# Where the second layer's gate products are folded, one row buffer or two, and padding products ahead of layer one

### What does this kernel compute?

```python
a_t = exp(8 * sigmoid(r_gate) * log(clip(sigmoid(a_param), 1e-6, 1 - 1e-6)))
x_gated = sqrt(max(1 - a_t * a_t, 1e-6)) * sigmoid(i_gate) * x
for t in range(S): h = a_t[:, t] * h + x_gated[:, t]; y[:, t] = h   # B=2, S=5056, D=256
# first experts: N=10112, E=8, F=1024, cap = N // E
order = argsort(-(y @ w_gate).flatten())   # a pair is passed over if the token is taken or the expert is full
z[mask] = relu(y[mask] @ w1[e]) @ w2[e]    # for each expert e, mask = assigned == e
# second experts
logits = (z / (|z| + 1e-6)) @ (emb / (|emb| + 1e-6)).T / tau
e = argmax(logits); gate_w = softmax(logits)[e]
out[mask] = gate_w * (relu(z[mask] @ w1_2[e]) @ w2_2[e])
```

### What was edited?

The folds are taken out of the search rounds (`AFTER_ROUND` no longer grows) and three, two and four steps stand behind the turns, the masks and the pools; the last three stand behind the last turn, and none is left among ranks and picks. A product step now takes two turned parts at once: the embeddings are the weights, in a zero-padded tile `en_wide` that puts expert i's products into rows 8i to 8i+7, and 512 columns of turned `w2` stream through; all experts add up in two PSUM banks. There are 32 turn steps and 16 product steps, and at the end one ACT copy, eight small turns and one more ACT copy bring the sums into `w2en`; DVE's copies (`fold_keep`) are gone. The scan uses two row buffers in turn, `w2room` and `w1room` (the first `w1` load now waits for the last store). `keep_busy(20, 3)` and `keep_busy(40, 3)` put 20 products of 512 columns before the picks and 40 behind them.

```diff
...
         hidl = sb("hidl", [P, FC, BLOCK], F32R)
-        w1st = sb("w1st", [P, HB, F], F32)
         RW = P + E
+        w1room = sb("w1room", [P, HB * F + SUB * D2], F32)
+        w1st = w1room[:, 0:HB * F].rearrange("p (h f) -> p h f", f=F)
+        xrow = w1room[:, HB * F:].rearrange("p (s d) -> p s d", d=D2)
+        assert CHUNK * HB * RW <= HB * F + SUB * D2
         w2room = sb("w2room", [P, max(FC * D, CHUNK * HB * RW)], F32)
         w2st = w2room[:, 0:FC * D].rearrange("p (c d) -> p c d", d=D)
-        xrow = sb("xrow", [P, SUB, D2], F32)
         yrow = sb("yrow", [P, 2, SUB, D2], F32)
...
         th_i = parts["th"].rearrange("p (b c) -> p b c", b=2)
-        rowbuf = w2room[:, 0:CHUNK * HB * RW].rearrange("p (t h c) -> p t h c", h=HB, c=RW)
-        row_logits = [rowbuf[:, :, 0, 0:E], rowbuf[:, :, 1, P:RW]]
-        stored_rows = w2room[:, 0:CHUNK * HB * RW].rearrange("p (t c) -> p t c", c=HB * RW)[:, :, E:E + D]
-        assert NS % 2 == 0 and LAST_TILES * HB * RW <= HB * CW
-        last_rows = parts["q"][:, HB * CW - LAST_TILES * HB * RW:HB * CW]
-        last_rowbuf = last_rows.rearrange("p (t h c) -> p t h c", h=HB, c=RW)
+        assert NS % 2 == 0
+        rows_w = [w2room[:, 0:CHUNK * HB * RW],
+                  w1room[:, 0:CHUNK * HB * RW]]
+        rowbuf = [a.rearrange("p (t h c) -> p t h c", h=HB, c=RW) for a in rows_w]
+        stored_rows = [a.rearrange("p (t c) -> p t c", c=HB * RW)[:, :, E:E + D] for a in rows_w]
+        en_wide = parts["q"][:, HB * CW - HB * E * (E * E + E):HB * CW].rearrange("p (h c) -> p h c", h=HB)
+        en_rows = parts["q"][0:E * E, HB * CW:HB * CW + FC * P]
 
...
         fold_from = [parts["gx"][:, k * HB * CW:k * HB * CW + FC * D].rearrange("p (c d) -> p c d", d=D) for k in range(2)]
-        fold_T = [parts["q"][:, HB * CW + k * 2 * HB * P:HB * CW + (k + 1) * 2 * HB * P].rearrange("p (h k) -> p h k", h=HB)
+        fold_T = [parts["q"][:, HB * CW + k * 4 * HB * P:HB * CW + (k + 1) * 4 * HB * P].rearrange("p (h k) -> p h k", h=HB)
                   for k in range(2)]
...
         FOLDS = E * PARTS
-        FOLD_STEPS = 2 * FOLDS
+        FOLD_STEPS = FOLDS + FOLDS // 2
+        assert PARTS == 4
         at = 2
...
         for k in range(PASSES):
-            AFTER_TURN.append(at + (2 if k > 0 else 0))
-            AFTER_MINE.append(AFTER_TURN[k] + (1 if k > 0 else 2))
-            AFTER_ROUND.append([AFTER_MINE[k] + 2 * (i + 1) for i in range(ROUNDS_OF[k] if k < SEARCHES else 0)])
+            AFTER_TURN.append(at + (3 if k > 0 else 0))
+            AFTER_MINE.append(AFTER_TURN[k] + (2 if k > 0 else 2))
+            AFTER_ROUND.append([AFTER_MINE[k] + 0 * (i + 1) - (i == ROUNDS_OF[k] - 1) * 0
+                                for i in range(ROUNDS_OF[k] if k < SEARCHES else 0)])
             AFTER_POOL.append(AFTER_ROUND[k][-1] if k < SEARCHES else AFTER_MINE[k] + 4)
             at = AFTER_POOL[k]
-        AFTER_RANKS = at + 5
-        AFTER_PICK = [AFTER_RANKS + 1 * (c + 1) for c in range(4)]
-        AFTER_PICK[-1] = FOLD_STEPS
-        assert AFTER_PICK[-2] <= FOLD_STEPS
+        AFTER_LAST = at + 3
+        assert AFTER_LAST <= FOLD_STEPS
 
...
 
-            if n == 0 or (n % 2 and n < FOLD_STEPS - 1):
-                return "turn", (n + 1) // 2
-            return "dots", n // 2 - 1 if n % 2 == 0 else FOLDS - 1
+            if n < 2:
+                return "turn", n
+            m = (n - 2) // 3
+            if n >= FOLD_STEPS - 1 or n % 3 == 0:
+                return "dots", m
+            return "turn", 2 * m + 2 + (n % 3 == 1)
         after_slots = arena.shape[1] - P
...
                 ge = m * E + e
-                if not (isinstance(ge, int) and ge == 0):
+                if isinstance(ge, int) and ge == 0:
+                    sp.wait_ge(rows_stored, 16 * NS)
+                else:
                     sp.wait_ge(wl_done, PIECES * ge - PIECES // 2)
...
 
-            def store_rows(s, tiles):
+            def store_rows(s, par, tiles):
                 if isinstance(s, int) and s == NS - 1:
...
                 pool.dma_start(h_rows[ds(s * CW, tiles * P), :].rearrange("(t p) c -> p t c", p=P),
-                               last_rows.rearrange("p (t c) -> p t c", c=HB * RW)[:, :, E:E + D]
-                               if isinstance(s, int) and s == NS - 1 else stored_rows[:, 0:tiles, :]
-                               ).then_inc(rows_stored, 16)
+                               stored_rows[par][:, 0:tiles, :]).then_inc(rows_stored, 16)
+                wait_alone(pool, (rows_stored, 16 * (s + 1)))
+                pool.sem_inc(rows_freed, 1)
 
...
                 if not (isinstance(s, int) and s == 0):
-                    store_rows(s - 1, CHUNK)
+                    store_rows(s - 1, 1 - par, CHUNK)
 
             pool.memset(yout[:, :, :], 0.0).then_inc(yout_zeroed, 1)
+            pool.sem_inc(rows_freed, 1)
             chunks(pool, stage)
-            store_rows(NS - 1, tiles_of[-1])
-
-            pool.wait_ge(rows_stored, 16 * NS)
+            pool.wait_ge(input_done, NS - 1)
+            pool.memset(en_wide, 0.0).then_inc(en_cleared, 1)
+            store_rows(NS - 1, 1, tiles_of[-1])
 
...
             act.wait_ge(emb_T, 1)
-            act.activation(enT[:, :, :], bank(5)[:, 0:16 * HB].rearrange("p (h c) -> p h c", h=HB)[:, :, 0:E], ACT.Copy
-                           ).then_inc(enT_made, 1)
+            act.wait_ge(en_cleared, 1)
+            act.activation(en_wide.rearrange("p h (x c) -> p h x c", x=E)[:, :, :, 0:E],
+                           bank(5)[:, 0:16 * HB].rearrange("p (h c) -> p h c", h=HB)[:, :, 0:E].unsqueeze(2)
+                           .to_broadcast([P, HB, E, E]), ACT.Copy).then_inc(enT_made, 1)
 
...
                 act.wait_ge(fold_turned, j + 1)
-                if j >= 2:
-                    act.wait_ge(fold_used, j - 1)
-                act.activation(fold_T[j % 2], bank(2 + j % 2).rearrange("p (h k) -> p h k", h=HB), ACT.Copy
-                               ).then_inc(fold_copied, 1)
+                if j >= 4:
+                    act.wait_ge(fold_used, j // 2 - 1)
+                act.activation(fold_T[j // 2 % 2][:, :, j % 2 * 2 * P:(j % 2 + 1) * 2 * P],
+                               bank(2 + j % 2).rearrange("p (h k) -> p h k", h=HB), ACT.Copy).then_inc(fold_copied, 1)
 
...
                 if k < SEARCHES + 2:
-                    if k == SEARCHES + 1:
-                        act.wait_ge(fold_kept, 1)
-                    high_part(0, 0, 2 * (k - SEARCHES), True)
-                    high_part(0, 0, 2 * (k - SEARCHES) + 1, True)
+                    high_part(0, 0, 2 * (k - SEARCHES))
+                    high_part(0, 0, 2 * (k - SEARCHES) + 1)
+            fold_copies(FOLD_STEPS)
+            act.wait_ge(fold_used, FOLDS // 2)
+            act.activation(en_rows, ps[0:E * E, 4 * 512:4 * 512 + FC * P], ACT.Copy).then_inc(en_summed, 1)
+            act.wait_ge(en_turned, 1)
+            act.activation(w2en.rearrange("p x c e -> p c x e"),
+                           bank(2).rearrange("p (c x e) -> p c x e", c=FC, x=E), ACT.Copy).then_inc(w2en_made, 1)
+            act.wait_ge(w2en_made, 1)
+            act.activation(w2h[:, 0, :, D:D + E], w2en[:, 0, :, :], ACT.Copy).then_inc(en_high, 1)
 
...
             for c in range(len(PICKS)):
-                fold_copies(AFTER_RANKS if c == 0 else AFTER_PICK[c - 1])
                 act.wait_ge(hi_made, c + 1)
...
                                ).then_inc(low_named, 1)
-            fold_copies(FOLD_STEPS)
             x_high(0, 0)
...
             def fold_dots(j):
-                i, c0 = j // PARTS, j % PARTS * 2
+                i = j // 2
                 if j == 0:
                     pe.wait_ge(enT_made, 1)
-                elif j % PARTS == 0 and i > 1:
-                    pe.wait_ge(fold_kept, i - 1)
-                pe.wait_ge(fold_copied, j + 1)
-                for c in range(2):
-                    for hf in range(HB):
-                        mm = pe.matmul(bank(4 + i % 2)[:, (c0 + c) * E:(c0 + c + 1) * E], fold_T[j % 2][:, hf, c * P:(c + 1) * P],
-                                       enT[:, hf, :], start=(hf == 0), stop=(hf == HB - 1))
+                pe.wait_ge(fold_copied, 2 * j + 2)
+                for hf in range(HB):
+                    mm = pe.matmul(bank(4 + j % 2)[0:E * E, :], en_wide[:, hf, i * E * E:(i + 1) * E * E],
+                                   fold_T[j % 2][:, hf, :], start=(i == 0 and hf == 0), stop=(i == E - 1 and hf == HB - 1))
                 mm.then_inc(fold_used, 1)
...
             turn_refused()
+            fold_steps(AFTER_LAST)
 
...
             pe.matmul(bank(7)[:, 0:E + 1], onesb[:, :], found9, start=True, stop=True).then_inc(found_summed, 1)
+            fold_steps(FOLD_STEPS)
             wait_alone(pe, (inexact_set, 1))
...
 
-            fold_steps(AFTER_RANKS)
+            pe.wait_ge(en_summed, 1)
+            for c in range(FC):
```

(70 more changed lines are left out.)

### Where does the old version spend its time?

How to read it: one execution, slowest core, us unless ns; L and a number is a source line. 1 busy time by engine, 2 the same in 40 slices (tenths; PEclk the granted TensorE clock), 3 DMA queues, 4 the chain that set the end, 5 groups by cost and what they waited for, 6 DMA issues and landing times.

```text
span 1324.6 us, 27410 instructions
## 1 busy us (share of the span) xinstructions
PE 1220.4 (92%) x9140; PEld 1166.0 (88%) x9142; DVE 761.0 (57%) x1931; ACT 704.0 (53%) x1202; POOL 375.3 (28%) x522
## 2 busy tenths in 40 slices
PE   4777689778999999999999998999999999999997
PEld 4666678778999999999999996999999999999996
DVE  4888867764666566566666665443444535334332
ACT  6989735124666666576676674343434434334332
POOL 0000000005544444534444432222223222223222
PEclk7989955558999999999999999999999999999999
DMA  6777643203213122212222214431133313111111
GB/s 230 251 282 284 211 156 95 64 1 97 88 57 105 57 93 76 83 65 80 73 81 72 81 33 135 143 107 44 35 108 111 106 44 102 48 48 38 45 42 43
DMA packets 59438, 129.64 MB, mean 98 GB/s; under 512 B 7782, under 2 KB 34671, under 8 KB 59344
## 3 DMA queue, kind: packets, MB, share of 16 engines
q1 hardware_dynamic: 40128, 75.13, 16.9%
q0 software_dynamic: 18224, 53.02, 12.5%
q10 hardware_dynamic: 992, 0.28, 0.1%
HBM read 95.14 MB, written 35.10 MB: 98 GB/s over the span
## 4 chain that ended last, share of the span: by engine, by line
PE 80%; DVE 7%; issue 6%; DMA 5%; ACT 1%; SPq 0%; POOL 0%; DVEq 0%; POOLq 0%; ACTq 0%
PE ps L1135 12%; PE ps L1139 12%; PE ps L1136 12%; PE ps L1174 11%; PE ps L1158 6%; PE ps L1160 6%; PE ps L1159 6%; PE ps L1173 5%; DMA h_rows<-w2room 3%; PE ps L1121 3%; PE ps L1008 2%; PE ps L995 1%; DVE w2room L1364 1%; DVE arena L1354 1%; PE ps L931 1%
## 5 line engine op out<-in xcount | busy, mean ns | idle before, releaser
L1135 PE MATMUL ps<-xTh,w1h 128*128 128x256 f32 x1312 | 375.6, 286 | 4.9 <-issue 3.0
L1139 PE MATMUL ps<-xTl,w1h 128*128 128x256 f32 x1312 | 372.3, 284 | 1.2 <-issue 1.2
L1136 PE MATMUL ps<-xTh,w1l 128*128 128x256 f32 x1312 | 371.7, 283 | 0.0
L1874 DVE SCALAR_TENSOR_TENSOR hidl<-ps,hidh 128x512 fp32r<-128x512 f32 x328 | 225.6, 691 | 224.9 <-ACT hidh L790 223.2
L790 ACT ACTIVATE hidh<-ps 128x512 fp32r<-128x512 f32 x328 | 195.0, 596 | 245.7 <-PE ps L1139 245.7
L1135 PEld LDWEIGHTS ps<-xTh,w1h 128*128 128x128 f32 x1312 | 251.8, 192 | 6.0 <-issue 3.4
L1136 PEld LDWEIGHTS ps<-xTh,w1l 128*128 128x128 f32 x1312 | 252.1, 192 | 1.7
L1139 PEld LDWEIGHTS ps<-xTl,w1h 128*128 128x128 f32 x1312 | 252.0, 192 | 1.8 <-issue 1.6
L1174 PE MATMUL ps<-w2hl,hidh 128*128 128x512 f32 x672 | 239.0, 399 | 1.2 <-DVE hidl L1874 1.2
L1158 PE MATMUL ps<-w2hl,hidh 128*128 128x264 f32 x640 | 185.1, 289 | 0.0
L1160 PE MATMUL ps<-w2hl,hidl 128*128 128x264 f32 x640 | 181.9, 284 | 0.0
(11 more groups left out here) (336 smaller groups left out, 1880.7 us busy)
## 6 DMA issues: line engine op xcount, KB each, us to landing
w1st<-in_moe_w_dram SPq DMA_DIRECT2D x16, 1024.0 KB, 5.3
w2room<-in_moe_w_dram SPq DMA_DIRECT2D x16, 1024.0 KB, 5.7
xrow<-y_rows POOLq DMA_DIRECT2D x43, 258.0 KB, 3.1
arena<-in_r_gate_dram SPq DMA_DIRECT2D x19, 512.0 KB, 4.7
arena<-in_i_gate_dram SPq DMA_DIRECT2D x19, 512.0 KB, 6.0
arena<-in_x_dram SPq DMA_DIRECT2D x19, 512.0 KB, 6.9
h_rows<-w2room POOLq DMA_DIRECT2D x9, 1024.0 KB, 7.5
arena<-in_moe_w_dram SPq DMA_DIRECT2D x8, 1024.0 KB, 5.5
```

The lines of the kernel that those rows point to most:

```text
L1135: pe.matmul(o, wh, xTh[:, hf, :], start=(hf == 0), stop=False)
L1136: pe.matmul(o, wl, xTh[:, hf, :], start=False, stop=False)
L1139: mm = pe.matmul(o, wh, xTl[:, hf, :], start=False, stop=(hf == HB - 1))
L1874: dve.scalar_tensor_tensor(out=hidl[:, 2 * fp:2 * fp + 2, :].rearrange("p c t -> p (c t)"), in0=bank(fp), scalar=0.0, in1=hidh[:, 2 * fp:2 ...
```

### How fast was the old version?

| | |
|---|---|
| time, median of 3 runs | 1326.8 us (1324.82 to 1328.3) |
| profiled execution | 1326.05 us, its span 1324.6 us |
| PE busy | 1220.4 us, 92% of the span |
| PEld busy | 1166.0 us, 88% |
| DVE busy | 761.0 us, 57% |
| ACT busy | 704.0 us, 53% |
| POOL busy | 375.3 us, 28% |

### What was predicted before the run?

It took ACT's busy 13.21 of 14.70 us to limit the scan's chunk, and ACT's counts and hand-overs the rounds. Gains of 5 + 3 + 4 + 2, plus 2 from faster passes, less 2, made 14 us: 1313 us, range 1303 to 1328.

### What happened to the run time?

Faster: a run takes 1.7% less time than it did.

| | before | after |
|---|---|---|
| median | 1327.55 us (1324.82 to 1328.31, 4 runs) | 1304.63 us (1301.12 to 1306.52, 4 runs) |
| ratio | | 0.9828, 95% interval 0.9802 to 0.9854 |
| span of the profiled execution | 1324.6 us | 1303.7 us |
| mean granted clock of TensorE | 0.931 | 0.973 |
| PE, DVE, ACT busy | 1220.4, 761.0, 704.0 us | 1195.7, 759.4, 704.3 us |

What follows compares the result with a forecast made beforehand.

Steps and rivals of the forecast that it cites:

- The scan: Scan chunks: a second row buffer removes DVE's wait for the store; 0.6 us a chunk, 5 us in all.
- The search rounds: Search rounds without fold steps: bound by ACT's two counts and hand-overs, 2.1 us a round; eight rounds give 3 us.
- The wide step and the clock: Folds: a wide step takes 2 us at full clock, 4 us at half; wide products raise the late passes' clock.
- the case that it stays at 0.50: Rival, all passes: clock stays at 0.50, each pass grows some 6 us, 1338 us; slower overall had 0.10.
- The late passes: Four late passes, six turns and three wide steps each: about 9 us hidden behind DVE at full clock; 2 us gained.
- cold steps: First wide steps after the idle search rounds: they stay cold and cost about 2 us.
- Ranks and picks: Rank-and-pick part: two product steps and one turn with its ACT copy leave the chain; some 4 us gained.
- The padding products: Ahead of layer one: they warm the clock, which was 0.84 in its first 15 us; 2 us gained.

### Why was the prediction right in its total, and which terms were not?

I forecast 1313 us, in a range of 1303 to 1328 us, and "faster" with a chance of 0.81. The kernel took 1304.63 us, inside the range but only 1.6 us above its lower end: I had summed up a gain of 14 us, and it was 23 us. The main cause of the outcome is the second row buffer in the scan: the scan ended 11.6 us earlier, more than half of the 20.9 us between the two spans. The row buffers alone, put into the kernel before, took it from 1325.93 to 1311.82 us, and with one buffer put back into the new kernel it took 1315.08 us and the scan ended at 177.75 us, as before (178.02 us).

**The scan: mechanism right, size wrong.** I gave 0.6 us a chunk, 5 us in all, because ACT was busy for 13.21 of a chunk's 14.70 us. The chunk fell from 14.99 to 13.27 us from store to store, 1.7 us. I had read ACT's idle 1.4 us in the chunk (8.2 us over six chunks waiting for DVE's gates) as a wait that would stay. It was the same wait one engine on: DVE runs its work in order, so a copy that waits for the store delays the gates behind it, and ACT waits for these. With the second buffer both waits are gone. The limit I used was then the right one: ACT's work is 13.2 us a chunk and the chunk is 13.27 us. ACT is not alone there, though. With 2 us of ACT's work left out the chunk stayed at 13.28 us, and with 2 us of DVE's left out as well it fell to 11.57 us while the DMA engines rose to a share of 0.98: DVE's chain takes as long as ACT's work, and the DMA engines did not bound it. So it does not hold that ahead of the layers no engine is busy nearly all the time: in the scan ACT was, for 13.21 of 14.70 us before and for 13.18 of 13.27 us now.

**The search rounds: right.** I said 2.1 us a round without fold steps and 3 us in all. Rounds took 2.15 us, and the two search passes gained 2.1 and 0.5 us, sizes by which the same code also differs between executions. The second had a wide step of 3.31 us, most of it at half clock, behind its first turn. Yet that the rounds are empty is not what pays. With the wide folds, but one step behind each round (three of the eight a wide one), the kernel took 1303.6 us, the same.

**The wide step and the clock: right, and the cause is the kind of product.** I estimated 2 us a wide step at full clock and 4 us at half, from a row of narrower products; they took 1.86 and 3.61 us. I expected the clock to rise in the late passes since wide products stream, and put the case that it stays at 0.50 at 1338 us. Through the fourth to sixth pass the clock stood at 1.00, where it had been 0.50 from the first search pass to the end of the picks. No run kept the wide products at half clock, so the 1338 us stay untested; what was tested is the reason: with narrow products at the same places the late passes ran at 0.50 and took 16.96 us instead of 11.17 us, and the kernel 1326.99 us, all of the gain gone. PE is shown busy for 100% of these slow passes and for 88% of the fast ones (9.86 of 11.20 us), so PE's busy share, by which one may want to judge, points the wrong way. Whether it is the 512 columns that stream, the 64 columns of weights or the fewer instructions was not separated. The Trainium skill, in TensorE: Matmul & The Clock Gate, section "What's actually happening", says that the default state is throttled and that activity releases the throttle. By that rule alone the busier PE would have had the clock; here 16.90 busy of 16.90 us stayed at 0.50, so activity cannot be read off the busy time of these rows.

**The late passes: their gain was smaller than their loss.** I set 2 us of gain against 2 us of cold steps. The cold steps, those at half clock, cost 2.3 us in the third pass (11.76 to 14.03 us), as I had said. The three passes behind it gained only 1.1 us, because DVE's own 8.72 us and some 2.0 us of waits a pass for PE's products bound them. With padding products in the rounds, so that the clock is up when the wide steps come, the second pass fell from 16.24 to 14.02 us and the third from 14.03 to 11.18 us, and the kernel took 1298.95 us. Of these 5.1 us one or so is chance: two other kernels with the same code up to there had 15.5 and 13.7 us in place of 16.24 and 14.03 us.

**Ranks and picks: 4 us said, 5.0 us measured.** I gave it to the steps taken out of the chain, and that is enough: the kernel with narrow products, whose picks have no steps among them either, needs 11.39 us for the four picks at a clock of 0.70, against 16.9 us before at 0.50. It is not the only way. The kernel before with the row buffers alone, whose fold steps all still stood there, gained 5.3 us in this stretch too, in which its clock rose from 0.50 to 0.93; its picks took 11.7 us. In the new kernel both hold.

**The padding products: wrong as a term of the sum.** I gave them 2 us, since layer one's first 15 us had run at 0.84. They made layer one's first block 1.9 us faster, but 40 of them last longer than the gather that they cover and hold its first turn back by 2.7 us, a loss of 0.8 us in all; the 20 ahead of the picks gave nothing (11.38 us with and without). Without any of them the kernel took 1301.72 us (ratio to before 0.9822, with them 0.9828: no difference); with 28 instead of 40 it took 1299.38 us (0.9797). That the stretch from the picks to layer one's second turn still gained 3.7 us, and the term did not pull the sum down, is luck; the next paragraph has what made it.

**What I did not see: the gather.** Layer one's first rows landed 8.93 us after the first gather began in the kernel before, and 4.67 us after in the new kernel without padding products; 4.3 us, of which the 40 products then used up 2.7 us. The kernel before with the row buffers alone shows the old picture, and the new kernel the new one (timelines: start, length, engine, line).

```profile
279.44 2.36 DVE L1772 TENSOR_TENSOR w1l<-w1room,w1h 128x1024 fp32r<-128x1024 f32 x2
279.56 2.02 POOL L568 DMA_INDIRECT arena<-h_rows,row  x1 [116.23 <-DVE row L1758]
...
281.88 2.02 POOL L568 DMA_INDIRECT arena<-h_rows,row  x1 [0.30 <-issue]
281.99 0.38 SPq L476 DMA_DIRECT2D w1room<-in_moe_w_dram  x1
```

```profile
277.32 1.04 POOL L571 DMA_INDIRECT arena<-h_rows,row  x1 [114.47 <-DVE row L1752]
...
277.96 2.35 DVE L1766 TENSOR_TENSOR w1l<-w1room,w1h 128x1024 fp32r<-128x1024 f32 x2
278.67 1.38 POOL L571 DMA_INDIRECT arena<-h_rows,row  x1 [0.30 <-issue]
...
280.35 1.92 POOL L571 DMA_INDIRECT arena<-h_rows,row  x1 [0.30 <-issue]
280.50 0.38 SPq L481 DMA_DIRECT2D w1room<-in_moe_w_dram  x1
...
282.57 0.95 POOL L571 DMA_INDIRECT arena<-h_rows,row  x1 [0.30 <-issue]
```

In the old kernel DVE's subtraction of the weights starts 0.12 us ahead of GpSimd's first gather. In the new kernel the gather starts 0.64 us ahead of it. Most of that shift is not DVE's: the subtraction stands 0.8 us behind the end of the cast to `row` in the old and 0.9 us in the new kernel, but the gather 0.9 us behind it in the old and 0.28 us in the new, and the profile shows no reason for this.

What the order costs can be read off. A gather with no subtraction beside it takes 0.95 us (1.04 us for the first one of the new kernel, which has a fill of DVE beside it). One that starts while a subtraction of 1.22 us runs takes 0.95 us and about what is left of that subtraction: 2.02 us where 1.1 us were left, 1.38 us where 0.51 us were left, 1.92 us where 1.10 us were left. The Trainium skill, in SBUF — State Buffer, section "SBUF: two separate sides", says that the port pair that DVE and GpSimd share is an exclusive lock: of a DVE operation with two SBUF inputs and a GpSimd operation that reads SBUF, the one that starts first has it for its whole instruction and the other is blocked. The trace agrees for the gather. For DVE it does not: the second subtraction ran beside the gather in its usual 1.22 us.

The 4.3 us by which the rows landed sooner split in two. The kernel before, its first two gathers, the load and the first turn:

```profile
296.00 2.02 POOL L561 DMA_INDIRECT arena<-h_rows,row  x1 [121.53 <-DVE row L1751]
...
298.33 2.01 POOL L561 DMA_INDIRECT arena<-h_rows,row  x1 [0.30 <-issue]
...
298.43 0.38 SPq L472 DMA_DIRECT2D w1st<-in_moe_w_dram  x1
...
304.93 1.09 PE L1121 MATMUL ps<-ident,arena 128*128 128x128 f32 x4 [4.11 <-DMA arena<-h_rows,row]
```

In the new kernel without padding products the first gather starts at 274.25 us, the second ends at 276.98 us, the load is issued at 277.44 us and the first turn starts at 278.92 us. From the start of the first gather to the end of the second the kernel before took 4.34 us and the new one without padding products 2.73 us, so 1.6 us are the longer gathers. From there to the landing it is 4.59 us against 1.94 us. This other part of 2.65 us lies behind the gathers, so waits for the subtraction do not make it. The load of the next weights was issued 1.91 us before the end of the second gather in the old kernel, and 0.46 us after it in the new one; that the load's transfer held the rows up fits this, but it was not tried.

**Behind the first blocks 0.8 us were given back.** The layers, which the change does not touch, took 1011.1 us from layer one's second turn to the end, against 1010.3 us. That part is not fixed either: with padding in the rounds and 28 products ahead of layer one it took 1019.6 us, because PE paused twice more at the loop of layer one's experts, for 2.29 and 2.37 us, and ran at a clock of 0.59 for 6 us after the first of these. So the two better versions, 1299.38 us and 1298.95 us, do not add up: together they took 1306.15 us. Both better versions overlap the new kernel in their intervals (0.978 to 0.9813 and 0.9791 to 0.9839 against 0.9802 to 0.9854). Their traces show the gain in the stretch that was changed: 2.6 us from the first gather to layer one's second turn for the 28 products, and 3.9 to 5.1 us in two passes for the products in the rounds.

### What carries over to other kernels?

A wait in the middle of an in-order engine is also the wait of whoever needs the work behind it: before taking the next engine's busy time plus its idle time as a limit, ask whether its idle time has the same root as the wait that the change removes. Where small products run at half clock, look at what PE streams, not at how busy the profile shows it: turning the same product round, so that 512 columns stream past 64 weights instead of 8 past 128, was worth 5.8 us in each of the last three passes here and 2.9 us in the one before them. Count padding products against the wait that they fill: 40 instead of 28 held the next stage back by 2.6 us and gave nothing more, and against none at all they cost 0.8 us.

### What did the hardware show that I had not expected?

- PE can be shown busy without a gap for 68 us (four passes of 17.0 us) and stay at a clock of 0.50, while its work was 8-column products behind 128x128 weight loads and 128-column turns.
- With three padding products a step the same code ran at 0.72, 0.91, 0.50 and 0.50 in four passes that follow each other, 12.6 us at best and 20.6 us at worst.
- GpSimd's indirect DMA took 0.95 us by itself and up to 2.02 us when a DVE subtraction of 1024 columns was running as it started: it waited for the rest of that subtraction, while the next one ran beside it at its usual length.
- Pauses of PE with no releaser, 1.3 to 2.6 us each, come at the loop over layer one's experts; their number changed from two to four between kernels that differ only in padding products more than a hundred microseconds earlier.
